# The last stage's first unit sums ahead of the first x_lo, and four idle products in place of five

### What does this kernel compute?

```python
def _moe_ref(x, w_skip, w_gate, w1, w2):
    ...
    for e in range(E):
        mask = e_idx == e
        h = np.maximum(xc[mask] @ w1[e], 0.0)
        y[mask] = gate_w[mask, None] * (h @ w2[e])
    out[do_compute] = xc + y

def _moe2_ref(x, w1, w2, w3, w_out):
    h = np.maximum(np.maximum(x @ w1, x @ w2), x @ w3)
    return (h @ w_out).astype(np.float32)
```

### Which lines change?

`unit_sums(0)` moves on VectorE from behind `split_x(0)` to between `split_w(0, 1)` and `split_x(0)`. On TensorE the second call of `keep_warm`, between the transposes of the first tile and the first product, makes four products in place of five. What is computed stays the same.

```diff
             dve.wait_ge(s_issued, 1)
             split_w(0, 0)
             split_w(0, 1)
+            unit_sums(0)
             split_x(0)
-            unit_sums(0)
...
             turn(0)
-            keep_warm(ps_y[0], ones[:, :], oh_row[:, 0:DM // P, :].rearrange("p t r -> p (t r)"), 5)
+            keep_warm(ps_y[0], ones[:, :], oh_row[:, 0:DM // P, :].rearrange("p t r -> p (t r)"), 4)
```

### Where does the old version spend its time?

The page is one execution under the profiler, slowest core; times in us unless marked ns, Lnnn a source line. Parts: engine busy times, 40 slices in busy tenths (PEclk is TensorE's granted clock), DMA queues, the critical chain, the costliest instruction groups (busy, mean ns, idle before and its releaser), DMA issues.

```text
span 685.0 us, 13091 instructions
## 1 busy us (share of the span) xinstructions
PE 658.6 (96%) x4868; PEld 552.6 (81%) x4869; DVE 467.1 (68%) x818; ACT 321.2 (47%) x502; POOL 178.8 (26%) x199
## 2 busy tenths in 40 slices
PE   4999965999999999999999999999999999999998
PEld 3788853798999999988888888888888888888886
DVE  4788858566676566699798895268888616887510
ACT  4454531555555555565564554245355523545311
POOL 7311221647766664533500003100000230000000
PEclk9999995899999999999999999999999999999999
DMA  8999964657566766630711015111111110110011
GB/s 305 415 341 335 345 231 179 228 165 245 190 222 224 263 214 209 220 105 8 277 62 62 32 61 185 61 62 47 47 62 62 46 77 31 63 62 31 1 62 62
DMA packets 32504, 101.05 MB, mean 148 GB/s; under 512 B 6012, under 2 KB 6156, under 8 KB 32336
## 3 DMA queue, kind: packets, MB, share of 16 engines
q1 hardware_dynamic: 26288, 87.12, 36.2%
q0 software_dynamic: 6176, 13.41, 5.3%
HBM read 87.11 MB, written 16.80 MB: 152 GB/s over the span
## 4 chain that ended last, share of the span: by engine, by line
PE 89%; DVE 4%; ACT 2%; issue 2%; DMA 1%; SPq 1%; DVEq 0%; ACTq 0%; POOLq 0%
PE ps_c L1505 8%; PE ps_c L1507 8%; PE ps_c L1506 8%; PE ps_b L1505 5%; PE ps_b L1507 5%; PE ps_b L1506 5%; PE ps_y L1505 4%; PE ps_y L1506 4%; PE ps_y L1507 4%; PE ps_h L1507 4%; PE ps_h L1506 4%; PE ps_h L1505 4%; PE ps_s L1400 4%; PE ps_o L1415 4%; PE ps_f L1507 2%; PE ps_f L1506 2%
## 5 line engine op out<-in xcount | busy, mean ns | idle before, releaser
L1148 DVE TENSOR_TENSOR w_lo<-raw,w_hi 128x1024 fp32r<-128x1024 f32 x64 | 80.0, 1261 | 44.8 <-ACT w_hi L767 34.0
L767 ACT ACTIVATE w_hi<-raw 128x1024 fp32r<-128x1024 f32 x64 | 67.9, 1061 | 58.2 <-PE ps_y L1507 46.1
L1171 DVE TENSOR_TENSOR u_lo<-u_f,u_hi 128x1792 fp32r<-128x1792 f32 x27 | 55.5, 2056 | 50.5 <-ACT u_hi L757 50.5
L1505 PE MATMUL ps_c<-c_hi,u_lo 128*128 128x512 f32 x216 | 85.3, 395 | 0.7
L1507 PE MATMUL ps_c<-c_hi,u_hi 128*128 128x512 f32 x216 | 84.1, 389 | 0.0
L1506 PE MATMUL ps_c<-c_lo,u_hi 128*128 128x512 f32 x216 | 84.1, 389 | 0.0
L1505 PE MATMUL ps_h<-x_hi,w_lo 128*128 128x256 f32 x256 | 72.7, 284 | 0.0
L1506 PE MATMUL ps_h<-x_lo,w_hi 128*128 128x256 f32 x256 | 72.5, 283 | 0.0
L1507 PE MATMUL ps_h<-x_hi,w_hi 128*128 128x256 f32 x256 | 72.4, 283 | 0.0
L712 POOL DMA_INDIRECT out<-f_out,order x16 | 17.8, 1115 | 208.9 <-ACT f_out L727 208.3
L727 ACT ACTIVATE f_u<-ps_c 128x512 f32<-128x512 f32 x58 | 34.8, 599 | 69.8 <-PE ps_c L1507 67.5
(11 more groups left out here) (217 smaller groups left out, 1516.4 us busy)
## 6 DMA issues: line engine op xcount, KB each, us to landing
raw<-wpack SPq DMA_DIRECT2D x64, 512.0 KB
u_f<-wunit SPq DMA_DIRECT2D x27, 512.0 KB, 3.2
v_sb<-vW SPq DMA_DIRECT2D x32, 390.0 KB, 5.2
k_sb<-kT SPq DMA_DIRECT2D x32, 250.0 KB, 4.9
q_sb<-qT SPq DMA_DIRECT2D x16, 384.0 KB, 5.7
x_dram<-x_buf SPq DMA_DIRECT2D x4, 1536.0 KB, 10.5
f_in<-x_dram SPq DMA_DIRECT2D x1, 2048.0 KB, 8.9
out<-f_out SPq DMA_DIRECT2D x8, 256.0 KB, 2.0
```

The lines of the kernel that those rows point to most:

```text
L767: act.activation(w_hi[c % RING][:, :], raw[:, c % RAW, :], ACT.Copy).then_inc(s_whi, 1)
L1148: dve.tensor_tensor(w_lo[c % RING][:, :], raw[:, c % RAW, :], w_hi[c % RING][:, :].bitcast(F32), ALU.subtract).then_inc(s_wlo, 1)
L1171: dve.tensor_tensor(u_lo[n % UBUF][:, 1:8, :], u_f[n % UBUF][:, 1:8, :], u_hi[n % 2][:, :, :].bitcast(F32), ALU.subtract).then_inc(s_ulo, 1)
L1505: pe.matmul(out_, a_lo, b_hi, start=first, stop=False, skip_group_check=goes_on)
```

### How fast was the old version?

| what | us |
|---|---|
| time, median of 3 runs (lowest, highest) | 686.46 (686.36, 686.53) |
| profiled execution, own time | 686.81 |
| profiled execution, span | 685.0 |
| TensorE products busy | 658.6 (96% of the span) |
| VectorE busy | 467.1 (68%) |
| ScalarE busy | 321.2 (47%) |

### What did the forecast say?

In the first expert tile TensorE was taken as the bound, fed through a chain of small steps. Removing the 0.79 us wait and gaining 0.1 us at the first product made 0.9: 686.46 - 0.9 = 685.56, predicted 685.6 us, range 685.0 to 686.7.

### Faster or slower?

Change in run time: -0.28%.

The changed kernel takes 685.06 us (median of 12 runs, 684.02 to 686.62) where the kernel before, on the same chip, takes 686.98 us (12 runs, 686.36 to 688.33). The ratio is 0.9972 with a 95% interval of 0.9963 to 0.9981, so the gain is 1.9 us, between 1.3 and 2.5. It is 0.28%, on the side to which I had given 0.08. The time lies inside the range, but by 0.06 us only and with luck: the forecast counted from the 686.46 us of three runs of the kernel before, and in twelve runs its median is 0.52 us higher. The gain itself is about twice the 0.9 us forecast.

What follows compares the result with a forecast made beforehand.

Steps and rivals of the forecast that it cites:

- the side to which I had given 0.08: Whole kernel: faster by over 0.2%, below 685.1 us, chance 0.08.
- VectorE's hole ahead of x_lo: First expert tile: VectorE idle 2.02 us from 120.02, waiting for ScalarE's x_hi; the 1.5 us of sums should fit.
- this wait: First expert tile: TensorE stands 0.79 us for h_lo, until 127.31; forecast to go entirely.
- the earlier first product: TensorE, first tile: one idle product fewer lets the first product start when x_lo is there, gaining 0.1 us.
- The way to the other side: Before the first product: a 0.3 us hole delays the clock's rise some 3 us, giving 687.1; slower by over 0.2%: 0.05.

### Why was the prediction right in mechanism and small in size?

**The cause.** In the kernel before, VectorE made the four sums behind x_lo, ScalarE's u_hi (1.70 us) had to wait for them, and h_hi and then h_lo of the first hidden block stood behind u_hi. TensorE was through with its 24 products and stood for h_lo. The prediction said that the sums fit into VectorE's hole ahead of x_lo, and that this wait goes. It did: in the trace after, the sums end at 121.13, x_lo starts at 122.13, and TensorE meets h_lo without a wait. The sums' move alone gives a ratio of 0.9967 (0.9954 to 0.9979), as much as the whole change (0.9972 and 0.9978 in two groups of runs). With a second copy of u_hi put behind the first, and nothing else, TensorE stood 0.53 us for h_lo again.

**What was mis-sized.** The prediction took 0.79 us for the wait and 0.1 us for the earlier first product, 0.9 in all; measured were 1.9 us (1.3 to 2.5). The time itself, 685.06 us, stayed just inside the range of 685.0 to 686.7 with luck: the 686.46 us from which the forecast subtracted was the median of three runs, and twelve gave 686.98. The 0.79 came from one execution, in which TensorE's clock was at half until past 123 us and its 24 products ended late. Chain and products run side by side: TensorE's wait is what is left of the chain when the products are done. A faster clock shortens the products, not the chain: u_hi took 1.70 us at either level. In a second execution of the very same kernel the clock was full more than four us earlier, and TensorE stood 2.09 us.

From the start of x_hi to the first product that needs h_lo, the old order took 5.9 to 6.6 us whatever the clock. The new order takes 1.38 us until the first halves of x_hi and x_lo are there and then the time of TensorE's 24 products, 4.35 us in all at full clock and 5.02 with the clock low at the first product. At full clock the new order gained 2.0 to 2.2 us in the traces. With the clock low it gained 0.92, the sum of the prediction, but in part by luck: the wait in that pair was 1.17 us, and the clock rose some 0.7 us later in the new order's trace. The medians alone don't show that the gain depends on the clock: without the nine idle products ahead of the transposes, where the clock was low in the traces, they are 1.2 us apart, which can't be told from 1.9.

The Trainium skill, page "TensorE: Matmul & The Clock Gate", section "What's actually happening", says that the number of half-clock products at a kernel's start varies between runs of one kernel. This rise is one in the middle of the program, and the two traces of the unchanged kernel agree with it there: the clock rises within 123 to 124 in one and within 119 to 120 in the other.

**What was missed.** At full clock the old order also met a collision. GpSimd copies x_nat (1.04 us) while VectorE makes the first sum, and the sum took 1.11 us in place of 0.42. With the copy moved out of the way the wait was 1.38 us in place of 2.09. In the first trace the copy was over at 123.26 and the sums began at 123.25, so nothing of this could be read there. The two waits, 0.79 and 2.09 us, differ by 1.30. Of that 0.68 is the longer chain (6.58 us in place of 5.90), which the collision explains. TensorE's 24 products give 0.45 (3.12 us in place of 3.57), and the first of them, 1.37 us behind x_hi's start in place of 1.54, gives 0.17. So the collision has about half of what the first trace hid, and the clock the other half. In the new order the sums are done before the copy starts. In all three traces where the first sum began during the copy, it ended 0.3 us behind the copy's end. What the copy now overlaps is x_lo, which takes 1.29 us, the same as where the copy was moved away. The Trainium skill, page "GPSIMD Engine Reference", section "8. Key points", names VectorE instructions with two SBUF inputs among those that contend with GpSimd. The traces agree: the sums read two of them, x_lo reads one operand from PSUM.

**The fifth idle product.** The 0.1 us forecast for it holds only at half clock, where five idle products last until x_lo is there. Four of them with the old order gave a ratio of 0.9993 (0.9984 to 1.0001), and at full clock the new order has the same 4.34 and 4.35 us with five and with four.

**The way to the other side.** The fear was that a new hole of 0.3 us would put the clock's rise off by some 3 us, a length that came from no row. In the traces of the changed kernel the hole is 0.55 us, the clock had risen before it, and it stays full through it. The mechanism exists at other sizes. With no idle product there the hole was 1.57 us, the clock fell in it, and the 24 products took 5.29 us in place of 2.97, though the median of that kernel, 0.9982 (0.9971 to 0.9992), is not worse by an amount that could be told. A hole as such doesn't do it: in the second trace of the kernel before TensorE stood 2.09 us at full clock, and in those of the changed kernel 1.36 and 1.35 us between two groups of transposes, and the clock stayed full. With the sums' work doubled ahead of x_lo TensorE stood 3.23 us, fell to half, its 24 products took 4.47 us, and the kernel was 0.35% slower than before.

**What stays open.** How often the clock is low at this place in untraced runs wasn't measured; two traces of the kernel before showed one of each. Why the second half of the gathered rows came late in both traces of the changed kernel and in no other, and why a hole of 1.57 us let the clock fall where one of 2.09 us didn't, are open too. The chances leaned too hard on one execution: a sum of 0.9 us made 0.2% (1.4 us) look far away.

### What carries over to other kernels?

A wait read from one trace is the difference of two paths. Where one of them is TensorE's and its clock may be at either level there, work out each path by itself and price the change at both levels. Look, too, at which work of GpSimd passes close by VectorE's instructions with two SBUF inputs: half a us of shift decides whether they meet. Fill a hole in an engine's order only to its size: 1.5 us of sums in 2.0 us gained 1.9 us, 3 us of them lost more than that. And look next at what the engine now waits for: taking the first block's products in the order in which their operands come, those that read x_lo last, was worth a further 0.5 to 0.6 us in the traces.

### What did the runs show of the hardware?

A VectorE subtraction of 128x256 from two SBUF operands took 0.41 to 0.43 us alone and 0.91 to 1.11 us under a GpSimd copy of 128x1024, while the copy kept its 1.04 to 1.05 us. Beside w_lo, a longer VectorE subtraction (two of 128x1024, 2.35 us), the same copy took 2.05 us. A subtraction with one operand in PSUM took 1.29 us for two in either case. TensorE's clock fell to half in a hole of 1.57 us behind a short burst of transposes in one trace, and stayed full through 0.55 us, 1.35 us and 1.36 us in the two of the changed kernel and through 2.09 us in one of the kernel before. With 3.23 us of standing it was at half when the products began. The nine idle products ahead of the transposes, 4 us of TensorE's time, bought nothing that the medians show: 0.9994 (0.9985 to 1.0004) without them in the old order, and 0.9976 in the new one beside 0.9972 and 0.9978 with them.
